# Address of the first layer's x and g, rows of the sinks' matmul, sign of the scores, and place of the weight splits

## What was changed

The bias of the first layer's activation, `half`, shrinks to 32 columns and goes ahead of x_hi, which moves x_hi, x_lo, g_hi, g_lo, ramp and g_full of the first layer 128 bytes up and the tiles behind them 128 bytes down; an unused tile `behind` moves x1_hi, x1_lo and raw1 of the second layer 256 bytes up. The matmul for the sinks reads 128 rows, of which those from 72 on are zeros, instead of 72 rows. The scores are scaled by -SCALE and the least is taken, which is the bias of the exponent; the exponent reads the scores with scale -1, and the negation of the maxima is gone. In each step the weight splits stand ahead of the maxima (VectorE) and of the copies of the transposed probabilities (ScalarE), and in the first chunk VectorE's splits are those of the step before.

```diff
--- before.py
+++ after.py
@@ -49,7 +49,7 @@
 LOW = 32
 SCALE = HD ** -0.5
 MASKED = -1e9
-LOWEST = -3.0e38
+HIGHEST = 3.0e38
 
 
 SPLITS_ALONE = {0: [0], 1: [1], 2: [2]}
@@ -115,10 +115,11 @@
         def sb0(name, shape, dt=F32):
             return first_layer.enter_context(nc.sbuf_tensor(name, shape, dt))
 
+
+        half = sb0("half", [P, 32])
         x_hi, x_lo = sb0("x_hi", [P, KT, CT], F32R), sb0("x_lo", [P, KT, CT], F32R)
         g_hi, g_lo = sb0("g_hi", [P, GR, CT], F32R), sb0("g_lo", [P, GR, CT], F32R)
         ramp, g_full = sb0("ramp", [P, 2, CT]), sb0("g_full", [P, 2, CT])
-        half = sb0("half", [P, 64])
 
 
         qs, ks = sb0("qs", [P, 2, CT]), sb0("ks", [P, 2, QB * SW])
@@ -137,6 +138,8 @@
         first_layer.close()
         g1_hi, g1_lo = sb("g1_hi", [P, GR, CT1], F32R), sb("g1_lo", [P, GR, CT1], F32R)
         ramp1, g1_full = sb("ramp1", [P, 1, CT1]), sb("g1_full", [P, 2, CT1])
+
+        behind = sb("behind", [P, 64])
         x1_hi, x1_lo = sb("x1_hi", [P, KT, CT1], F32R), sb("x1_lo", [P, KT, CT1], F32R)
         raw1 = sb("raw1", [P, 3, KT * GW])
 
@@ -148,7 +151,7 @@
         ident_loaded, half_set = sem("ident_loaded"), sem("half_set")
         waited_act, waited_dve = sem("waited_act"), sem("waited_dve")
         first_qk_loaded, first_v_loaded = [sem(f"first_qk_loaded{p}") for p in range(PAIRS)], [sem(f"first_v_loaded{p}") for p in range(PAIRS)]
-        first_scores, first_max, first_neg_max, first_exp = sem("first_scores"), sem("first_max"), sem("first_neg_max"), sem("first_exp")
+        first_scores, first_max, first_exp = sem("first_scores"), sem("first_max"), sem("first_exp")
         first_sum, first_inv, first_probs, first_probs_t = sem("first_sum"), sem("first_inv"), sem("first_probs"), sem("first_probs_t")
         first_copied, first_attn = sem("first_copied"), sem("first_attn")
         qk_loaded = [sem(f"qk_loaded{n}") for n in range(4)]
@@ -163,7 +166,7 @@
         ramp_ready, g_hi_ready, x_hi_ready, y_written, w_hi_ready = sem("ramp_ready"), sem("g_hi_ready"), sem("x_hi_ready"), sem("y_written"), sem("w_hi_ready")
         bent_ready, qk_hi_ready, qk_lo_ready = sem("bent_ready"), sem("qk_hi_ready"), sem("qk_lo_ready")
 
-        max_done, neg_max_ready, sum_done, inv_ready, probs_ready = sem("max_done"), sem("neg_max_ready"), sem("sum_done"), sem("inv_ready"), sem("probs_ready")
+        max_done, sum_done, inv_ready, probs_ready = sem("max_done"), sem("sum_done"), sem("inv_ready"), sem("probs_ready")
         zeros_set, sinks_lo_ready = sem("zeros_set"), sem("sinks_lo_ready")
         g_ready, g_lo_ready, x_lo_ready, w_lo_ready = sem("g_ready"), sem("g_lo_ready"), sem("x_lo_ready"), sem("w_lo_ready")
 
@@ -258,6 +261,10 @@
 
         def splits_first(t):
             return [EARLY + t] if EARLY + t < NW else []
+
+        def splits_first_lo(t):
+
+            return splits_first(t - 1) if t > 0 else []
 
         def splits_last(t):
             return [at[n] for n in swaps(t)]
@@ -489,7 +496,7 @@
                         dims = slice(HD * hh, HD * (hh + 1))
                         pe.matmul(o_ps[dims, queries], vs[:, s, block, dims], probs_t[:, hh, keys_t],
                                   start=(block == 1), stop=False, skip_group_check=True)
-                pe.matmul(o_ps[:, 0:CT], vsink_parts[0:KS, :], sinks_t[0:KS, :], start=False, stop=True,
+                pe.matmul(o_ps[:, 0:CT], vsink_parts[:, :], sinks_t[:, :], start=False, stop=True,
                           skip_group_check=True).then_inc(attn_ready, 1)
 
             def hidden(layer, c, t):
@@ -564,13 +571,13 @@
         def _(act):
             def first_exponents(p):
                 banks = flight[p % IN_FLIGHT][0]
-                act.wait_ge(first_neg_max, p + 1)
+                act.wait_ge(first_max, (p + 1) * 2 * QB)
                 if p >= IN_FLIGHT:
                     act.wait_ge(first_probs_t, 2 * (p - IN_FLIGHT + 1))
                 for hh in range(2):
                     for j in range(QB):
                         nc.scalar.activation(seen_probs(p, hh)[:, SEEN_OF[j]], banks[hh][:, SEEN_OF[j]], ACT.Exp,
-                                             bias=tops[:, p % IN_FLIGHT, hh, j:j + 1],
+                                             scale=-1.0, bias=tops[:, p % IN_FLIGHT, hh, j:j + 1],
                                              accum_out=totals[:, p % IN_FLIGHT, hh, j:j + 1]).then_inc(first_exp, 1)
 
             def first_copies(p):
@@ -598,9 +605,9 @@
                 if hh == 0 and not begins(c, p):
                     act.wait_ge(probs_t_ready, pairs_before(c, p) * 2)
                     act.wait_ge(sinks_t_ready, pairs_before(c, p))
-                act.wait_ge(neg_max_ready, heads_before(c, h) + 1)
+                act.wait_ge(max_done, (heads_before(c, h) + 1) * QB)
                 for j in range(QB):
-                    nc.scalar.activation(probs[:, j, hh * SW:(hh + 1) * SW], s_ps[j][:, 0:SW], ACT.Exp, bias=top[:, hh, j:j + 1],
+                    nc.scalar.activation(probs[:, j, hh * SW:(hh + 1) * SW], s_ps[j][:, 0:SW], ACT.Exp, scale=-1.0, bias=top[:, hh, j:j + 1],
                                          accum_out=total[:, hh, j:j + 1]).then_inc(exp_done, 1)
 
             def copy_probs_t(c, h):
@@ -709,13 +716,13 @@
                     if t > 0 and t not in PARTS_FIRST:
                         part_hi(layer, c, t - 1)
                     activate(layer, c, t)
+                    for i in (splits(t) if splits else ()):
+                        split_weights(i)
                     if attend is not None:
                         behind_layer(attend, t)
-                    for i in (splits(t) if splits else ()):
-                        split_weights(i)
 
             act.wait_ge(half_set, 1)
-            act.wait_ge(zeros_set, 1)
+            act.wait_ge(zeros_set, 2)
 
             nc.scalar.activation(t_ps[:, 0:1], half[:, 0:1], ACT.Exp)
             first_exponents(0)
@@ -745,6 +752,7 @@
 
         @block.vector
         def _(dve):
+
             def first_maxima(p):
                 banks = flight[p % IN_FLIGHT][0]
                 if p == 0:
@@ -755,11 +763,8 @@
                 for hh in range(2):
                     for j in range(QB):
                         seen = banks[hh][:, SEEN_OF[j]]
-                        nc.vector.tensor_tensor_reduce(seen, seen, mask[:, SEEN_OF[j]], SCALE, LOWEST, ALU.add, ALU.max,
+                        nc.vector.tensor_tensor_reduce(seen, seen, mask[:, SEEN_OF[j]], -SCALE, HIGHEST, ALU.add, ALU.min,
                                                        tops[:, p % IN_FLIGHT, hh, j:j + 1]).then_inc(first_max, 1)
-                dve.wait_ge(first_max, (p + 1) * 2 * QB)
-                at_once = tops[:, p % IN_FLIGHT, :, :]
-                nc.vector.tensor_scalar(at_once, at_once, -1.0, None, ALU.mult).then_inc(first_neg_max, 1)
 
             def first_normalise(p):
                 dve.wait_ge(first_exp, (p + 1) * 2 * QB)
@@ -795,9 +800,7 @@
                     dve.wait_ge(scores_ready, heads_before(c, h) * QB + (j + 1))
                     dve.sem_inc(waited_dve, 1)
                     nc.vector.tensor_tensor_reduce(s_ps[j][:, 0:SW], s_ps[j][:, 0:SW], mask[:, mask_at + j * MW:mask_at + j * MW + SW],
-                                                   SCALE, LOWEST, ALU.add, ALU.max, top[:, hh, j:j + 1]).then_inc(max_done, 1)
-                dve.wait_ge(max_done, (heads_before(c, h) + 1) * QB)
-                nc.vector.tensor_scalar(top[:, hh, :], top[:, hh, :], -1.0, None, ALU.mult).then_inc(neg_max_ready, 1)
+                                                   -SCALE, HIGHEST, ALU.add, ALU.min, top[:, hh, j:j + 1]).then_inc(max_done, 1)
 
             def normalise(c, h):
                 p, hh = h // 2, h % 2
@@ -885,13 +888,14 @@
                     if t > 0 and t not in PARTS_FIRST:
                         part_lo(layer, c, t - 1)
                     activate(layer, c, t)
+                    for i in (splits(t) if splits else ()):
+                        split_weights(i)
                     if attend is not None:
                         behind_layer(attend, t)
-                    for i in (splits(t) if splits else ()):
-                        split_weights(i)
 
             nc.vector.memset(half[:, :], 0.5).then_inc(half_set, 1)
             nc.vector.memset(sinks_t[:, :].bitcast(F32), 0.0).then_inc(zeros_set, 1)
+            nc.vector.memset(vsink_parts[:, :].bitcast(F32), 0.0).then_inc(zeros_set, 1)
             first_maxima(0)
             first_maxima(1)
             first_normalise(0)
@@ -911,7 +915,7 @@
                 split_weights(i)
             first_x(3)
             split_head(1, 0)
-            layer_chunk(0, 0, 1, splits_first)
+            layer_chunk(0, 0, 1, splits_first_lo)
             with dve.Fori(0, NC - 2) as last:
                 between(0, 0, last, last + 1, last + 1, last + 2)
                 layer_chunk(0, last + 1, last + 2)
```

## The program it belongs to

```python
# q, k, v: (2, 8, 768, 64); n_sink 4, window 128; q and k are scaled up by about 31
scores = np.matmul(q, k.transpose(0, 1, 3, 2)) / np.sqrt(64)
keep = is_sink | in_window          # causal window of 128 keys, and the first 4 keys
scores = np.where(keep, scores, -1e9)
a = np.exp(scores - scores.max(-1)); a = a / (a.sum(-1) + 1e-9)
x = (a @ v)                         # laid out as 1536 tokens x 512
h = x @ w_in                        # 512 x 2048
g = np.where(h >= 1, h, np.where(h <= -1, 0, (h + 1) ** 2 / 4))
x = g @ w_out                       # 2048 x 512
h = x @ w2_in
g = np.where(h > 0, h, np.exp(np.minimum(h, 0)) - 1)
y = g @ w2_out
```

## The kernel as it stood

| | before |
|---|---|
| median of three runs | 644.91 us |
| profiled execution | 642.58 us, span 640.9 us |
| TensorE matmul busy | 620.9 us (97%) |
| VectorE busy | 339.5 us (53%) |
| ScalarE busy | 388.2 us (61%) |
| GpSimd busy | 74.7 us (12%) |
| chain that ended last | TensorE 85%, VectorE 7%, ScalarE 5%, issue 2% |
| mean granted TensorE clock | 0.999 |

### One profiled run, no edit

How to read it: one execution, slowest core, us unless ns; L and a number is a source line. 1 busy time by engine, 2 the same in 40 slices (tenths; PEclk the granted TensorE clock), 3 DMA queues, 4 the chain that set the end, 5 groups by cost and what they waited for, 6 DMA issues and landing times.

```text
span 640.9 us, 12200 instructions
## 1 busy us (share of the span) xinstructions
PE 620.9 (97%) x4164; PEld 554.8 (87%) x4164; DVE 339.5 (53%) x898; ACT 388.2 (61%) x926; POOL 74.7 (12%) x147
## 2 busy tenths in 40 slices
PE   5799999999999999999999999999999999999997
PEld 3688899999999999999999988888888888888886
DVE  6799948666775677477646663322332222322221
ACT  5888867876876787777767764333443333533333
POOL 5213203221221223123000000000000000000000
PEclk9999999999999999999999999999999999999999
DMA  7764212321321222123045600000100000100001
GB/s 272 236 220 144 68 39 73 98 66 31 98 89 39 64 89 89 33 70 103 0 166 164 197 1 0 1 1 1 66 0 0 0 1 1 65 0 0 0 0 65
DMA packets 15276, 42.49 MB, mean 66 GB/s; under 512 B 2852, under 2 KB 4536, under 8 KB 15248
## 3 DMA queue, kind: packets, MB, share of 16 engines
q0 software_dynamic: 7040, 20.57, 10.6%
q1 hardware_dynamic: 8208, 21.56, 9.8%
HBM read 38.98 MB, written 3.15 MB: 66 GB/s over the span
## 4 chain that ended last, share of the span: by engine, by line
PE 85%; DVE 7%; ACT 5%; issue 2%; DMA 0%; ACTq 0%; SPq 0%; DVEq 0%
PE h_ps L507 13%; PE h_ps L509 13%; PE h_ps L508 12%; PE y_ps L522 9%; PE y_ps L524 9%; PE y_ps L523 9%; PE s_ps L524 3%; PE s_ps L523 3%; PE s_ps L522 3%; PE o_ps L490 3%; PE t_ps L470 2%; DVE wout_lo L842 1%; PE s_ps L461 1%; PE s_ps L460 1%; DVE win_lo L842 1%
## 5 line engine op out<-in xcount | busy, mean ns | idle before, releaser
L507 PE MATMUL h_ps<-x_hi,win_hi 128*128 128x256 f32 (+1 forms) x576 | 184.7, 321 | 0.6 <-DVE g_full L866 0.3
L509 PE MATMUL h_ps<-x_hi,win_lo 128*128 128x256 f32 (+1 forms) x576 | 182.8, 317 | 0.0
L508 PE MATMUL h_ps<-x_lo,win_hi 128*128 128x256 f32 (+1 forms) x576 | 182.4, 317 | 0.0
L522 PE MATMUL y_ps<-g_hi,wout_hi 128*128 128x256 f32 (+1 forms) x480 | 145.5, 303 | 1.8 <-DVE g_lo L855 1.8
L524 PE MATMUL y_ps<-g_hi,wout_lo 128*128 128x256 f32 (+1 forms) x480 | 144.9, 302 | 0.0
L523 PE MATMUL y_ps<-g_lo,wout_hi 128*128 128x256 f32 (+1 forms) x480 | 144.8, 302 | 0.0
L507 PEld LDWEIGHTS h_ps<-x_hi,win_hi 128*128 128x128 f32 x576 | 108.1, 188 | 10.1 <-DVE g_full L866 1.1
L508 PEld LDWEIGHTS h_ps<-x_lo,win_hi 128*128 128x128 f32 x576 | 108.1, 188 | 8.4
L509 PEld LDWEIGHTS h_ps<-x_hi,win_lo 128*128 128x128 f32 x576 | 108.2, 188 | 7.2
L870 DVE SCALAR_TENSOR_TENSOR g_full<-g_full,h_ps 128x512 f32<-128x512 f32 x48 | 33.0, 688 | 151.9 <-ACT g_full L677 151.9
L855 DVE TENSOR_TENSOR g_lo<-g_full,g_hi 128x256 fp32r<-128x256 f32 (+1 forms) x144 | 73.7, 512 | 53.3 <-ACT g_hi L662 52.6
(11 more groups left out here) (109 smaller groups left out, 814.0 us busy)
## 6 DMA issues: line engine op xcount, KB each, us to landing
ks<-in_k POOLq DMA_DIRECT2D x40, 260.0 KB, 2.9
raw<-in_w_in SPq DMA_DIRECT2D x11, 512.0 KB, 4.3
raw<-in_w_out SPq DMA_DIRECT2D x11, 512.0 KB, 3.9
qs<-in_q POOLq DMA_DIRECT2D x40, 128.0 KB, 2.7
vals<-in_v POOLq DMA_DIRECT2D x20, 192.0 KB, 3.0
out_y<-xy SPq DMA_DIRECT2D x12, 256.0 KB, 2.1
xy<-in_w_in SPq DMA_DIRECT2D x5, 512.0 KB, 5.1
xy<-in_w_out SPq DMA_DIRECT2D x5, 512.0 KB, 4.1
```

The costliest lines, as they stand in the source:

```text
L507: pe.matmul(o, win_hi[:, k, f], x_hi[:, k, :], start=(k == 0), stop=False)
L508: pe.matmul(o, win_hi[:, k, f], x_lo[:, k, :], start=False, stop=False)
L509: last = pe.matmul(o, win_lo[:, k, f], x_hi[:, k, :], start=False, stop=(k == KT - 1))
L522: pe.matmul(o, wout_hi[:, t, cols], g_hi[:, t % GR, :], start=begin, stop=False, skip_group_check=True)
```

## Forecast, written ahead of the run

TensorE was taken to bound nearly the whole kernel; 2.1 us of its waits, 0.3 us in the ramp and 0.2 us for the sinks' matmul made 2.6 us off 644.9, so 642.3 us, range 639.0 to 645.3.

## Timing with the edit

Run time stayed within half a per cent, down by 0.46%.

The changed kernel takes 641.17 us (median of 20 runs), the kernel before, run beside it, 644.17 us: a ratio of 0.9954, with a 95% interval of 0.9941 to 0.9968. That is 3.0 us (0.46%) less, inside the range, and 0.4 us more than the 2.6 us that were forecast.

A forecast was written before the change was run, and what follows sets the result against it.

The forecast's parts named there:

- Moving x and g by 128 bytes: I count nothing.: First layer's streamed tiles: matmuls streaming k_hi and k_lo from other offsets start 0.12 us apart like x_hi's, so no gain.
- Outside the ramp and the first chunk TensorE is 97% to 100% busy, so freeing the other engines buys nothing.: Kernel after the first 24 us and first chunk: TensorE bounds it, so less VectorE or ScalarE work gains nothing.
- can move: Only the ramp and the first chunk, where weights are split beside attention, were said able to change in time.
- fills the time in which VectorE waits for scores: Weight splits ahead of the maxima use VectorE's waiting time; part of the reordering, counted within the 2.1 us.
- Of the 4.2 us that TensorE waits, half comes back, 2.1 us.: 24 to 90 us: TensorE waits 3.4 us for q_parts, 0.6 g_lo, 0.2 g_full; half of it is regained.
- The negation is worth about 0.2 us a head, 1.6 us over the first chunk, and 0.3 us in the ramp.: VectorE's chain: removal saves 1.6 us over eight heads; one negation in the ramp, before the first exponents, saves 0.3 us.
- The sinks' matmul on 128 rows brings 0.2 us, at best 2 us.: Sinks' matmul on TensorE: 0.17 us idle for weights, blamed on preceding 64-column matmuls; 0.2 us counted, at best 20 times 0.1.
- The strongest way to the other side: Maxima behind the split delay ScalarE's exponents, holding up ramp and g_hi; first chunk grows 2 us, to 647 us; slower 0.08.

## Looking back

### Why the forecast was near and its reasons were not

The forecast was 2.6 us less, all of it from the lighter and reordered work of VectorE and ScalarE and from the sinks' matmul. The measured 3.0 us less are near it by luck, since two errors cancelled. The main cause of the outcome is the address of x and g, the tiles that TensorE streams in the first layer: with those addresses (and what moves with them) changed alone the kernel was 5.3 us faster (ratio 0.9918, interval 0.9891 to 0.9945). With x_hi, x_lo, g_hi and g_lo of the first layer moved by 128 bytes, and ramp, g_full and the second layer's x by 256 bytes, but the attention's tiles left where they were, it was 4.6 us faster (0.9929, 0.9899 to 0.9958). All the rest of the change, at the old addresses, cost 1.5 us (1.0024, 1.0004 to 1.0045). Put together from separate runs: 5.3 less for the addresses, 1.4 less for the negation, 3.8 more for the order of the splits, 2.9 us less in sum, against 3.0 measured. The intervals of the parts are 1.3 to 1.7 us to either side, so the sum fits no better than that; from the addresses and all the rest together it is 3.8 us less.

- **"Moving x and g by 128 bytes: I count nothing."** This step failed, and it is the largest. It was argued from matmuls that stream k_hi and k_lo from other offsets and start 0.12 us apart like those of x_hi. That is a comparison at 0.01 us resolution among places that may all be slow, and 0.12 us could not show a difference of 3 ns. In the four middle chunks (the second to the fifth of the first layer) the mean step from start to start fell from 117.6 ns to 114.5 ns with the addresses alone changed (115.5 ns in the whole change). Over the 384 matmuls of a chunk that is 1.2 us, and these chunks got 1.1 us shorter, from 59.5 to 58.4 us. The steps are of two kinds, about 113.3 and 117.8 ns, and the address changes their shares: of 1483 steps in these chunks 5% were 115 ns or less in the kernel before (0% to 3% in the three others at the old addresses), 76% with the addresses alone changed, 85% with x and g moved and the attention's tiles left, 54% in the whole change. Why the whole change has fewer of them at the same addresses is open. A term that is multiplied by 2304 (the 384 matmuls of six chunks) has to be read to the nanosecond.
- **"Outside the ramp and the first chunk TensorE is 97% to 100% busy, so freeing the other engines buys nothing."** True as far as it goes (the ramp is the first 24 us): with the negation alone removed the middle chunks stayed at 59.5 us. But that only the ramp and the first chunk "can move" was wrong: an engine that is busy all the time can still run at another pace, and there the gain was.
- **The weight split ahead of the maxima "fills the time in which VectorE waits for scores".** Failed in sign. VectorE did not wait there: ahead of none of the 16 maxima in the first chunk of the kernel before was it idle. In one step of it the first maximum began 0.38 us after g_full, and with the split between them, in the kernel with the order alone changed, 1.47 us after. ScalarE's exponents then waited 9.3 us for their bias instead of 4.2, TensorE waited 7.5 us instead of 4.2 for the other engines, and the kernel was 3.8 us slower (1.0059, 1.0038 to 1.0080).
- **Of the 4.2 us that TensorE waits, half comes back, 2.1 us.** Instead those waits grew to 6.4 us in the whole change. Without the new order, the removal of the negation did take some back, 0.7 us of the waits for q_parts.
- **The negation is worth about 0.2 us a head, 1.6 us over the first chunk, and 0.3 us in the ramp.** Right in kind and roughly in size: alone its removal gave 1.4 us (0.9978, 0.9958 to 0.9999). The rows given for it show less than 0.2 us, though: the split starts 0.08 us after the negation (50.10 and 50.18 us), which itself lasts 0.17 us. For the 0.3 us in the ramp the forecast gave no row, and the runs do not tell the ramp's part from the first chunk's.
- **The sinks' matmul on 128 rows brings 0.2 us, at best 2 us.** From its start to the next matmul's it was 0.222 us with 72 rows and 0.224 us with 128 (medians of 20), and the idle time ahead of its weight load was 3.4 us in 20 times in both, so nothing is seen of a gain. It was not run alone. That the time hangs on the 64-column matmuls before it stays a belief; nothing here tested it.
- **The strongest way to the other side** (maxima behind the split delay the exponents on ScalarE, and the kernel takes 2 us more) is what the new order did by itself, at 3.8 us. It was named, and then its opposite was put into the sum; the addresses hid it.

The difference between the two profiles in the sixth chunk (46.4 us before, 45.1 us after) should not be laid to the addresses. With the order alone changed, at the old addresses, it was 45.1 us, and with x and g moved and the attention's tiles left 46.3 us. In each of these the 334 steps between two pauses are nearly all of one kind, quick in the chunks of 45.1 us and slow in the others. What decides which is open. It seems to differ from one execution to the next as well: of 15 executions of the kernel before with a mean granted clock of 0.999 or more, seven took 641.5 to 642.0 us, six 642.8 to 643.2 and two 643.8, and the sixth chunk's two lengths are 1.3 us apart. That these are the same two paces is not shown, as each kernel has one trace.

### What to carry to other kernels

Where one engine is busy all the time, read the step from start to start over hundreds of its instructions, to the nanosecond, look whether the steps fall into kinds, and compare kernels that differ in nothing but the addresses of the tiles it streams. Time the parts of a bundled change one by one: here a part worth 5.3 us paid for one that cost 3.8 us. Before putting long work ahead of a short piece that another engine waits for, look at how long the short piece really waits for its own input; here that was next to nothing.

### What the runs showed of the hardware

- The address of the tiles that TensorE streams (its moving operand) changes its pace at a full granted clock. For 256 columns the mean step in the middle chunks was 117.6 to 117.8 ns with x and g at 192 within 256 bytes (four kernels), 114.1 to 115.5 ns at 64 (three kernels), and 118.8 ns at 0 (one); for 512 columns 228.9 ns at 192 (seven) and 233.3 ns at 64 (one). A shift of the second layer's x by 256 bytes left the 228.9 ns as they were. So neither "64 is good" nor "192 is bad" holds by itself, and a shift by 128 bytes is enough to matter. What the address has to fit (the weights' address, the rows of x, the other engines' reading and writing of the same tiles) was not tried.
- The Trainium skill ("TensorE: Matmul & The Clock Gate", section "Wait — 56ns, not 53.3ns?") gives the warm step as columns over 2.4 GHz and about 2.5 ns; by that an estimate for 256 columns is 109.2 ns. The steps measured here are 5 to 10 ns longer at each of the three places, so for this kernel the measurement decides.
- At 192 and 64 within 256 bytes TensorE has two paces for 256 columns, 113.3 and 117.8 ns a step. It keeps one while matmuls follow each other without a break (334 steps in a row, 38 to 39 us), and can take the other after a pause of some tenths of a microsecond. At one set of addresses and with the same work on TensorE the sixth chunk took 46.4 us in the profiled execution of the kernel before and 45.1 us in those with the order alone or the negation alone changed. So the address shifts how often each pace is taken, and does not fix it.
